# Attention steps, weight-sum staging and copy order moved between slots of a fused attention and two-layer feed-forward kernel

### What does this kernel compute?

```python
def sm_attn(qq, kk, vv):                       # scale = 64 ** -0.5
    s = scale * np.matmul(qq, kk.transpose(0, 1, 3, 2))
    s = s - np.max(s, axis=-1, keepdims=True)
    a = np.exp(s)
    a = a / (np.sum(a, axis=-1, keepdims=True) + 1e-09)
    return np.matmul(a, vv)
# q, k, v: (8 batches, 8 heads, 576, 64); p: (8, 8, 32, 64)
p_packed = sm_attn(p, k, v)                    # first attention
out = sm_attn(q, p_packed, p_packed)           # second attention
x = out.transpose(0, 2, 1, 3).reshape(4608, 512)
h = x @ w_in                                   # 512 -> 2048
x = (np.maximum(h, 0) + alpha * np.minimum(h, 0)) @ w_out
g, val = x @ w_gate, x @ w_val                 # 512 -> 1536
return (g / (1 + np.exp(-g)) * val) @ w_down   # 1536 -> 512
```

### What does the change do?

The plan moves entries, and some of them to another engine. The early second attentions, those with `turn2=MID`, take their maximum, exponential, sum and normalising one slot sooner, except that with `norm=9` the sum goes to the third slot and the normalising stays; (2, 1) joins them. The table of reciprocals `row_recs` is made on ScalarE, both halves together, rather than on VectorE. The keep of slot 144 goes to slot 151 and its sums are staged in `ystage` rather than in `s1`. In the last slot of a chunk, the entries of `OUT` come behind the copy of `acc` rather than ahead of it.

```diff
@@ -99,6 +99,7 @@
         MID[s + 1].append(("exp1", b, half))
         BACK[s + 1].append(("rec", b, half))
     s = at + turn
+    MID[s].append(("table", b))
     for t in range(ST):
         if t:
             FRONT[s + t].append(("packed", b, t - 1))
@@ -108,12 +109,14 @@
 
 
 def _second_attention(b, c, at, norm=3, turn2=BACK):
+
+    early = int(turn2 is MID)
     FRONT[at].append(("scores2", b, c))
     turn2[at].append(("turn2", b, c))
-    BACK[at + 1].append(("max2", b, c))
-    MID[at + 2].append(("exp2", b, c))
-    BACK[at + 2].append(("sum2", b, c))
-    BACK[at + norm].append(("norm2", b, c))
+    BACK[at + 1 - early].append(("max2", b, c))
+    MID[at + 2 - early].append(("exp2", b, c))
+    BACK[at + (2 - early if norm == 3 else 3)].append(("sum2", b, c))
+    BACK[at + (norm - early if norm == 3 else norm)].append(("norm2", b, c))
 
 
 for _n in range(2, 4):
@@ -134,7 +137,7 @@
 BACK[42].append(("attn", 1, 1))
 _first_attention(3, 42, 7)
 _second_attention(2, 0, 44, turn2=MID)
-_second_attention(2, 1, 47, 9)
+_second_attention(2, 1, 47, 9, MID)
 BACK[51].append(("attn", 2, 0))
 for _p in range(1, B // 2):
     _s = 64 * _p
@@ -174,11 +177,13 @@
 
 
 
-KEEP_AT = [75, 98, 115, 120, 138, 144, 162, 179, 184, 204, 211, 216, 221, 226, 231, 236, 241, 246]
+KEEP_AT = [75, 98, 115, 120, 138, 151, 162, 179, 184, 204, 211, 216, 221, 226, 231, 236, 241, 246]
 assert len(KEEP_AT) == NKEEP
 
 SPREAD = 200
 
+
+STAGED = KEEP_AT.index(151)
 EARLY_KEEPS = sum(s + 2 < SLOTS - 2 * NT1 for s in KEEP_AT)
 for _j, _s in enumerate(KEEP_AT):
     for _i, _off in enumerate((0, 1, 3, 4) if _s < SPREAD else (0, 0, 1, 2)):
@@ -243,11 +248,10 @@
         PLAN.append(("set0",))
     if _s + 2 < SLOTS:
         PLAN.append(("gF", _s + 2))
-    PLAN += OUT[_s]
     if _s % NT1 < NT1 - 1:
-        PLAN += BACK[_s] + [("y", _s)]
+        PLAN += OUT[_s] + BACK[_s] + [("y", _s)]
     else:
-        PLAN += [("y", _s), ("ycopy", _s // NT1)] + BACK[_s]
+        PLAN += [("y", _s), ("ycopy", _s // NT1)] + OUT[_s] + BACK[_s]
 
 
 
@@ -575,7 +579,7 @@
             return 2 * T_HIGHS.index(step) + k + 1 if r == 0 else len(T_HIGHS) * (r + 1) + T_HIGHS.index(step) + 1
 
         def weight_sums(j):
-            return (f(4224, 1024) if j < EARLY_KEEPS else late_sums[:, :])
+            return (f(2880, 1024) if j == STAGED else f(4224, 1024) if j < EARLY_KEEPS else late_sums[:, :])
 
 
         def g_of(s):
@@ -1230,6 +1234,17 @@
                 once.wait_ge(attnF0_ready, half + 1)
                 copy(attn[:, 0, half, 0:CH], attnF[:, 0, half * CH:(half + 1) * CH]).then_inc(attn0_high, 1)
 
+            def table(b):
+
+                once.wait_ge(rec_ready, 2 * b)
+                if b == 1:
+                    once.wait_ge(sp_done, 2)
+                else:
+                    once.wait_ge(spread_done, b - 1)
+                for half in range(2):
+                    ins = copy(row_recs[:, half, :], row_heads[:, b % 2, :], scale=rec1[:, half:half + 1])
+                ins.then_inc(spread_ready, 1)
+
             def split_p(b):
                 once.wait_ge(scores1_done, 2 * (b - 1))
                 once.wait_ge(p_landed, 16 * b + 16)
@@ -1246,7 +1261,7 @@
                     once.wait_ge(rec_ready, 2 * (b - 1))
                 sums = before(e, "sums") // 2
                 if sums:
-                    once.wait_ge(*low_of(("s", sums - 1, 1)))
+                    once.wait_ge(*low_of(("s", sums - 2 if sums - 1 == STAGED else sums - 1, 1)))
                 nc.scalar.activation(s1[:, half, :].rearrange("p (c n) -> p c n", c=2), scores,
                                      ACT.Exp, bias=nmax1[:, half:half + 1], accum_out=sum1[:, half:half + 1]
                                      ).then_inc(exp1_done, 1)
@@ -1311,6 +1326,8 @@
 
             def y_copy(c):
                 once.wait_ge(y_stored, 16 * c)
+                if before(("sums", STAGED, 0), "ycopy") == c:
+                    once.wait_ge(*low_of(("s", STAGED, 1)))
                 for m in (0, 2):
                     once.wait_ge(y_bank_done, 3 * c + m + 1)
                     copy(ystage[:, m, :], acc[:, m, 0:CH]).then_inc(y_copied_act, 1)
@@ -1417,6 +1434,8 @@
                     packedT(e[1])
                 elif e[0] == "exp2":
                     exp2(e)
+                elif e[0] == "table":
+                    table(e[1])
                 elif e[0] == "mixAout":
                     mix_a(("mixA",) + e[1:])
                 elif e[0] == "mixout":
@@ -1480,7 +1499,10 @@
                     a12, a21 = a21, a12
                 s1_, s2_, s3_, s4_ = [weight_sums(j)[:, 256 * i:256 * i + 256] for i in range(4)]
                 if half == 0:
-                    once.wait_ge(turned, ST * firsts_before(e))
+                    if j == STAGED:
+                        once.wait_ge(y_stored, 16 * before(e, "ycopy"))
+                    else:
+                        once.wait_ge(turned, ST * firsts_before(e))
                     if j >= EARLY_KEEPS:
                         once.wait_ge(packed_done, B - 1)
                     if j:
@@ -1512,12 +1534,10 @@
                 n = NTH[e]
                 h = slice(half, half + 1)
                 once.wait_ge(exp1_done, n + 1)
+                once.wait_ge(spread_ready, b - 1)
                 nc.vector.tensor_scalar(eps1[:, h], sum1[:, h], EPS, None, ALU.add).then_inc(den1_step, 1)
                 once.wait_ge(den1_step, n + 1)
                 nc.vector.reciprocal(rec1[:, h], eps1[:, h]).then_inc(rec_ready, 1)
-                once.wait_ge(rec_ready, n + 1)
-                nc.vector.tensor_scalar(row_recs[:, half, :], row_heads[:, b % 2, :], rec1[:, h], None, ALU.mult
-                                        ).then_inc(spread_ready, 1)
 
             def max1_0(half):
                 once.wait_ge(s1_done, half + 1)
@@ -1542,7 +1562,7 @@
                                         over_head(row_recs[:, half, :]), ALU.mult).then_inc(sp_done, 1)
 
             def spread(b):
-                once.wait_ge(spread_ready, 2 * b)
+                once.wait_ge(spread_ready, b)
                 if b == 1:
                     once.wait_ge(pT_done, 2)
                 else:
```

### What does the profiler show before the change?

The page is one execution under the profiler, slowest core; times in us unless marked ns, Lnnn a source line. Parts: engine busy times, 40 slices in busy tenths (PEclk is TensorE's granted clock), DMA queues, the critical chain, the costliest instruction groups (busy, mean ns, idle before and its releaser), DMA issues.

```text
span 1576.5 us, 24844 instructions
## 1 busy us (share of the span) xinstructions
PE 1556.8 (99%) x9330; PEld 1436.2 (91%) x9330; DVE 1116.2 (71%) x1968; ACT 708.5 (45%) x1412; POOL 176.6 (11%) x193
## 2 busy tenths in 40 slices
PE   9999999999999999999999999999999999999999
PEld 6899999999999999999988888888888889999999
DVE  4555668877898778887855587557765685667666
ACT  4665567455675557655622243224421252233223
POOL 2654331000100001014300000000000000000000
PEclk9999999999999999999999999999999999999999
DMA  8343323332544335257566666766666667877866
GB/s 270 115 128 114 81 86 104 120 119 86 176 138 146 119 101 175 85 207 252 203 238 213 235 201 188 240 229 223 184 232 224 214 206 252 301 269 245 292 204 221
DMA packets 132518, 293.15 MB, mean 186 GB/s; under 512 B 13472, under 2 KB 41136, under 8 KB 132400
## 3 DMA queue, kind: packets, MB, share of 16 engines
q1 hardware_dynamic: 120560, 249.08, 49.9%
q0 software_dynamic: 11840, 42.48, 7.0%
HBM read 239.61 MB, written 51.90 MB: 185 GB/s over the span
## 4 chain that ended last, share of the span: by engine, by line
PE 87%; DVE 10%; ACT 1%; issue 1%; DMA 1%; POOL 0%; DVEq 0%; ACTq 0%; POOLq 0%
PE acc L1026 11%; PE side L813 9%; PE h L813 9%; PE side L814 9%; PE side L815 9%; PE h L815 9%; PE h L814 9%; PE acc L1030 6%; PE acc L813 5%; PE acc L815 5%; PE acc L814 5%; DVE piece L1466 2%; DVE mixed L1466 2%; DVE floats L1684 1%; DVE g L1466 1%
## 5 line engine op out<-in xcount | busy, mean ns | idle before, releaser
L1026 PE MATMUL acc<-g,w 128*128 128x288 f32 x1792 | 272.3, 294 | 0.0
L1026 PEld LDWEIGHTS acc<-g,w 128*128 128x128 f32 x1792 | 249.0, 188 | 0.0
L813 PE MATMUL h<-attn,mixed 128*128 128x288 f32 x512 | 157.8, 308 | 6.6 <-DVE g L1466 3.6
L1164 ACT ACTIVATE g<-floats 128x288 fp32r<-128x288 f32 x192 | 85.3, 444 | 171.2 <-DVE floats L1684 119.6
L1352 ACT ACTIVATE rows_b<-side 128x512 f32<-128x512 f32 (+1 forms) x60 | 33.4, 556 | 285.6 <-PE side L815 285.6
L1030 PE MATMUL acc<-g,w 128*128 128x288 f32 x896 | 156.3, 296 | 0.4 <-DVE g L1466 0.4
L815 PE MATMUL h<-attn,mixed 128*128 128x288 f32 x512 | 151.0, 295 | 0.0
L814 PE MATMUL h<-attn,mixed 128*128 128x288 f32 x512 | 150.9, 295 | 0.0
L1030 PEld LDWEIGHTS acc<-g,w 128*128 128x128 f32 x896 | 131.2, 188 | 0.8 <-DVE g L1466 0.8
L1164 ACT ACTIVATE piece<-floats 128x512 fp32r<-128x512 f32 (+3 forms) x217 | 128.6, 616 | 4.8 <-PE side L815 2.9
L1466 DVE TENSOR_TENSOR g<-floats,g 128x288 fp32r<-128x288 f32 x192 | 87.4, 455 | 50.5 <-ACT g L1164 49.1
(11 more groups left out here) (292 smaller groups left out, 3934.1 us busy)
## 6 DMA issues: line engine op xcount, KB each, us to landing
ring<-w_scratch SPq DMA_DIRECT2D x90, 512.0 KB, 4.4
wring<-d_scratch SPq DMA_DIRECT2D x168, 256.0 KB, 3.0
ring_c<-w_scratch SPq DMA_DIRECT2D x60, 512.0 KB, 4.0
w_scratch<-piece POOLq DMA_DIRECT2D x36, 512.0 KB, 3.8
floats<-w_in SPq DMA_DIRECT2D x64, 256.0 KB, 3.1
ring_b<-w_scratch SPq DMA_DIRECT2D x30, 512.0 KB, 5.1
d_scratch<-piece POOLq DMA_DIRECT2D x42, 256.0 KB, 3.7
ring<-d_scratch SPq DMA_DIRECT2D x42, 256.0 KB, 2.9
```

Source lines behind the costliest of these rows:

```text
L813: pe.matmul(dst, w[0], x[0], start=start, stop=False, **kw)
L1026: pe.matmul(acc[:, m, 0:CH], w2[:, j, x, m * P:(m + 1) * P], g[:, s % 2, 0, :], start=False, stop=False)
L1164: return nc.scalar.activation(dst, src, ACT.Copy, **kw)
```

### How long did it take before?

| | before |
|---|---|
| median of three runs | 1577.51 us |
| the profiled execution | 1578.34 us |
| its span in the profile | 1576.5 us |
| TensorE (PE) busy | 1556.8 us, 99% |
| VectorE (DVE) busy | 1116.2 us, 71% |
| ScalarE (ACT) busy | 708.5 us, 45% |
| GpSimd (POOL) busy | 176.6 us, 11% |
| granted clock of TensorE | 1.0 |

### What happened to the run time?

Faster: a run takes 0.63% less time than it did.

The kernel after takes 1569.39 us (median of six runs, 1568.73 to 1570.29) against 1578.33 us for the kernel before, run beside it (six runs, 1576.84 to 1579.36): 8.9 us less. The ratio is 0.9937, with a 95% interval of 0.9923 to 0.9952.

The account below looks back on a forecast made before the run. TensorE, busy 99%, was taken as the limit, so only its idle time in the slots could return: 2.0 + 1.6 - 0.4 + 1.4 - 0.3 + 0.3 = 4.6 us, from 1577.5 to 1572.9 us, range 1570.0 to 1577.0 us.

Parts of the forecast that it names:

- The copy of the accumulator: At a chunk's end, putting mixing output entries behind the copy ends TensorE's waits in three places: some 2.0 us back.
- The keep of slot 144: Three weight splits precede TensorE's 1.57 us wait; moving to slot 151 gives 1.6 us, may cost 0.4 us there.
- The table of reciprocals on ScalarE: Making the table on ScalarE relieves VectorE of fourteen tiny operations, worth 0.3 us.
- The attention steps: Around slot 33 both attentions' sums coincide; a sum one slot later gives 1.4 us, other early attentions lose 0.3 us.
- The loss that I feared in the first slots: Rival: denser VectorE in first fifty slots, plus stores at slots 151 to 158, open waits; 1581 us; chance of slower 0.04.

### Why was the prediction right in direction and wrong in size?

The prediction said that TensorE is the limit, that the change can give back only stalls of it in the slots, and that these carry to the end. That held: the time is 8.9 us less (1569.39 against 1578.33 us), the products are the same, and the kernel after is 8.9 us ahead when the slots end. It named three places and the table, and all of them gave. What failed is the pricing: of the keep, of the attention steps and of the table. Gains below are read from two traces laid side by side, slot by slot, unless a median is named.

- **The copy of the accumulator, said to be worth 2.0 us.** Right in place and size: alone it gave 2.2 us in the three places where mixing entries had stood ahead of the copy. The size owes something to luck. The wait of 0.96 us cost 1.23 us, and a new wait for the mixing's output took 0.39 us of that back; neither was in the sum, and they nearly cancel.
- **The keep of slot 144 (weight sums of the second layer, made, split and stored), said to be worth 1.6 - 0.4 = 1.2 us.** This step failed. Moved alone it gave 2.7 us. Both halves were off. The price of the old place was read from a single wait of 1.57 us, when there was a second of 0.37 us behind it, and each wait costs more than its idle time: the two stretches became shorter by 2.00 and 0.73 us. And the new place cost nothing, though I had charged 0.4 us on the mere sight of value pieces there. Besides, the keep had a price that the one trace didn't show. Its store to HBM, issued behind the chunk's output store, took 6.7 us in that trace and 8.5 us in another, where TensorE then waited 1.50 us more; three of six traces with this keep in its old place show such a wait. With everything changed but this keep the kernel took 1572.3 to 1576.4 us, and with the keep moved 1568.7 to 1570.3 us. By the ratios to the kernel before, which ran beside each, the keep is worth 3.9 us, both moved alone and put back alone (4.8 us by the bare medians of two groups), of which the slots show 2.7 us. The intervals of the ratios, over 1.5 us to either side, are wider than the 1.2 us between.
- **The table of reciprocals on ScalarE, said to be worth 0.3 us as fourteen tiny operations.** This was the worst error of kind. Alone it gave 3.7 us, and put back on VectorE with all else changed it cost 1.7 us. The operations are 4 elements wide and their mean is 0.34 us, but two of them take 1.00 and 0.91 us. They had started while a subtraction of GpSimd ran and ended with it, ahead of the subtraction that makes the low part of `g`, for which TensorE waits. "Tiny" was an average over unlike cases; the sum needed the two durations at the stall. They account for 1.5 of the 3.7 us; at slot 34 the gain of 1.3 us came because the operations behind the table's got out of the way of GpSimd's next subtraction, and at two late slots 0.23 us of VectorE work less gave 0.25 us each.
- **The attention steps, said to be worth 1.4 - 0.3 = 1.1 us.** This term failed too. Undersized alone, where they gave 2.4 us, and nearly nothing in company: with everything changed but these steps, the kernel took 1569.60 us, and 1569.39 us with them. The stall of 1.72 us at slot 34 was put down to two sums that fall together. Only part of it is that. Leaving out one operation on 18 elements, which GpSimd's subtraction had stretched from 0.17 to 1.10 us, cut it to 0.67 us. Steps and table both relieve the same stall, the one by moving the held operations, the other by letting them run before GpSimd begins (0.18 us in place of 1.10 us with the table alone), so their gains overlap: 2.4 + 3.7 us alone, 4.1 us together. And the sum put two other stalls at nothing: the 0.94 us at slot 10, which the table gave back, and the 0.91 us for the turning of (2, 1) at slot 48, where the change gained 1.34 us and lost 0.41 us to a new wait.
- **The loss that I feared in the first slots** is real and small. There is a new wait of 0.26 us at slot 6, and one of 0.24 us at slot 7, where the kernel before had 0.25 us; the table alone removes that one. Both are from attention (0, 1); with its steps put back they were gone, and the first 63 us were 0.9 us shorter.

The main cause of the 8.9 us is thus that TensorE no longer waits for a late VectorE in eight places (waits of 0.94, 1.72, 0.91, 0.24, 0.96, 1.57, 0.37 and 0.96 us), against a few new waits of 0.34 us and less. By part it is 4.1 us where attention steps and the table had been in the way; 2.7 us, and more in some runs, at the keep; 2.2 us at three copies. Of the 4.1 us about half, by an estimate, is the hold by GpSimd's subtractions: taking away a held operation gave 1.10 us at slot 10, 1.05 us at slot 34 and 0.40 us at slot 48, less 0.2 us each for the operation itself. In numbers of the prediction, 1.2 us for the keep should have been 2.7 us and 1.4 us for steps and table 4.1 us.

What stays open: how much of the kernel before's spread, 1576.7 to 1582.0 us in runs of different groups, is the late store. The runs without the keep at slot 144 are the narrower ones in most cases and not in all: the kernel with attention (0, 1) late and two other keeps moved spread over 3.7 us, and the kernel without the addition of 1e-9, which has the keep in its old place, over 1.6 us. And no run moved GpSimd's subtractions, or the chunk's output store, and left VectorE's work as it was: both holds were relieved from the other side only.

### What carries over to other kernels?

Where one engine is busy 99%, price each of its stalls by laying the timelines side by side, not by the idle column: it leaves out the first 0.16 us of a wait and the slower restart, here 6.7 us of idle time went and 8.7 us of span. Don't use an operation's mean to price it at a stall; look up its duration there, and when it is far above the mean, look for what else ended at that moment. And two edits that relieve the same stall don't add up: the pair gave 4.1 us and the parts 2.4 and 3.7 us, so take each out of the whole before you keep it.

### What did the runs show of the hardware?

- A VectorE operation can be held by GpSimd for the rest of GpSimd's instruction. Operations of 0.17 to 0.75 us took 0.91 to 1.68 us, and the small ones ended about 0.03 us behind GpSimd's subtraction (70.48 against 70.45 us, 153.03 against 152.99 us); the normalising, which needs 0.75 us itself, ended 0.62 us behind (225.47 against 224.85 us), nearly as if it had begun its work only then. In the same stretches a reduction, a reciprocal, a scalar operation on a single element (0.14 us, at 69.19 us) and subtractions that read one input from PSUM were not held. All that were held read two inputs from SBUF, or were scalar operations with one input and an output of 4 or 18 elements in SBUF. In the trace of the kernel before sixteen such operations begin inside a GpSimd subtraction, and all end behind it, the six small ones by 0.03 to 0.06 us and the ten wide ones by 0.31 to 0.67 us. The Trainium skill, "SBUF — State Buffer", section "SBUF: two separate sides", calls the port pair shared by VectorE and GpSimd an exclusive lock, taken for the whole instruction by whichever starts first: a GpSimd operation, or a VectorE operation in a 2-port mode or with two SBUF inputs (the latter only against a GpSimd operation that reads SBUF, as the subtractions here do). The traces agree, with the ends above. That the single element escapes is what the rows show; no run here was made for it.
- A wait of TensorE costs more than the idle time in its row: 1.72 us stood for 1.96 us, 0.91 for 1.34 us, 1.57 and 0.37 for 2.73 us, 0.96 for 1.23 us. Matmuls that start 0.13 us apart are listed as 0.29 us long, and the second one behind a wait starts 0.24 us after the first.
- Stores of 512 KB had a median of 3.8 us to landing. That of the keep at slot 144, issued 0.8 us behind a store of 576 KB, took 6.6 to 8.5 us in six traces, and two others so issued in the trace of the kernel before 6.5 and 5.8 us. One at 702 us, with no such store right ahead, took 6.1 us, so the order alone may not be the cause; no run tested it.
